# Moving scatters, row requests and the clearing of output banks in a three-stage kernel

**Profile.** One profiled execution on the slowest core, in us unless ns is written; L12 is line 12 of the kernel. 1 busy time (PEld: TensorE's weight loads), 2 busy tenths in 40 slices (PEclk: granted clock), 3 DMA queues, 4 the chain that ended last, 5 costly groups with the idle time before them and its releaser, 6 DMA issues. The chain is left out here.

```text
span 1031.2 us, 17535 instructions
## 1 busy us (share of the span) xinstructions
PE 902.7 (88%) x5555; PEld 792.1 (77%) x5555; DVE 676.2 (66%) x1178; ACT 537.1 (52%) x1059; POOL 483.9 (47%) x289
## 2 busy tenths in 40 slices
PE   3798989854999999999999799899999899999993
PEld 2676777643988878888789578789899798898882
DVE  5889888766344444654434777767677677687672
ACT  2343434221343334343334777687777787777771
POOL 4776969627077255555700322342432432532522
PEclk9788787876999999999999999999999999999997
DMA  7486645335144243344510200010100100100000
GB/s 200 117 246 193 204 134 178 132 106 162 32 152 142 78 154 108 125 139 155 172 61 32 101 1 1 21 41 0 61 0 0 61 0 0 61 0 1 31 1 31
DMA packets 31279, 88.54 MB, mean 86 GB/s; under 512 B 3856, under 2 KB 16240, under 8 KB 31216
## 3 DMA queue, kind: packets, MB, share of 16 engines
q1 hardware_dynamic: 19216, 65.68, 20.9%
q10 hardware_dynamic: 8928, 12.45, 3.7%
q0 software_dynamic: 3072, 9.59, 2.5%
HBM read 70.33 MB, written 17.36 MB: 85 GB/s over the span
## 5 line engine op out<-in xcount | busy, mean ns | idle before, releaser
L428 POOL TENSOR_TENSOR gl<-gg,gh 128x512 fp32r<-128x512 f32 x96 | 135.1, 1407 | 326.3 <-DVE gh L1005 326.2
L1248 PE MATMUL ps<-whi,gh 128*128 128x384 f32 x384 | 132.9, 346 | 21.2 <-DVE xc L1013 11.3
L994 DVE SCALAR_TENSOR_TENSOR am<-tn,yz 128x512 f32<-128x512 f32 x96 | 130.0, 1355 | 18.5 <-ACT yz L646 18.1
L1250 PE MATMUL ps<-whi,gl 128*128 128x384 f32 x384 | 131.6, 343 | 0.0
L1249 PE MATMUL ps<-wlo,gh 128*128 128x384 f32 x384 | 130.6, 340 | 0.0
L1155 PE MATMUL ps<-xh,whi 128*128 (+1 forms) x288 | 116.2, 403 | 5.0 <-DVE gg L1001 4.6
L997 DVE SCALAR_TENSOR_TENSOR am<-am,yz 128x512 f32<-128x512 f32 x96 | 69.1, 720 | 78.2 <-ACT am L626 78.2
L1157 PE MATMUL ps<-xh,wlo 128*128 (+1 forms) x288 | 114.4, 397 | 0.0
L1156 PE MATMUL ps<-xl,whi 128*128 (+1 forms) x288 | 114.4, 397 | 0.0
L380 POOL TENSOR_TENSOR wlo<-raw,whi 128x1536 fp32r<-128x1536 f32 x32 | 111.8, 3495 | 2.7
L626 ACT ACTIVATE am<-am,cst 128x512 f32<-128x512 f32 x96 | 69.4, 723 | 82.8 <-DVE am L994 82.8
(11 more groups left out here) (153 smaller groups left out, 2021.4 us busy)
## 6 DMA issues: line engine op xcount, KB each, us to landing
raw<-in_wall SPq DMA_DIRECT2D x40, 768.0 KB, 4.2
rkb<-in_rk SPq DMA_DIRECT2D x16, 672.0 KB, 5.7
xg<-expert_rows ACTq DMA_DIRECT2D x31, 198.0 KB, 3.1
expert_out<-yo ACTq DMA_DIRECT2D x31, 194.0 KB, 2.4
decay<-in_wdec SPq DMA_DIRECT2D x16, 338.6 KB, 3.6
vt_in<-in_vt SPq DMA_DIRECT2D x16, 336.0 KB, 6.2
xin<-expert_out SPq DMA_DIRECT2D x6, 776.0 KB, 4.4
vb<-in_vv SPq DMA_DIRECT2D x16, 288.0 KB, 4.7
```

Source lines behind the costliest of these rows:

```text
L428: nc.gpsimd.tensor_tensor(gl[:, f % 4], gg[:, :], gh[:, f % 4].bitcast(F32), ALU.subtract).then_inc(s_gl, 1)
L994: nc.vector.scalar_tensor_tensor(out=am[:, par], in0=tn[:, par], scalar=4.0, in1=yz[:, par], op0=ALU.add, op1=ALU.mult).then_inc(s_a, 1)
L1248: pe.matmul(o, high, hi, start=(f == 0), stop=False)
L1250: last = pe.matmul(o, low, hi, start=False, stop=(f == FT2 - 1))
```

**Timings so far.**

| what | value |
|---|---|
| time, median of 3 runs | 1033.89 us (1031.19 to 1038.55) |
| time of the profiled execution | 1033.15 us |
| span of its profile | 1031.2 us |
| mean granted TensorE clock | 0.94 |
| TensorE (PE) busy | 902.7 us, 88% |
| VectorE (DVE) busy | 676.2 us, 66% |
| ScalarE (ACT) busy | 537.1 us, 52% |
| GpSimd (POOL) busy | 483.9 us, 47% |

**Task.**

```python
# stage 1: decayed linear attention, B, H, S, D = 4, 8, 768, 48
for t in range(S):
    cur = einsum('bhd,bhe->bhde', u[None] * kt, vt)
    y[:, :, t] = einsum('bhd,bhde->bhe', rt, state + cur)
    state = wt[:, :, :, None] * state + einsum('bhd,bhe->bhde', kt, vt)
x = y.transpose(0, 2, 1, 3).reshape(3072, 384)
# stage 2: each token to the one expert of 8 with the largest cosine logit
h = maximum(x[mask] @ w1[e], 0.0)             # w1[e]: 384 x 1024
out[mask] = gate_w[mask, None] * (h @ w2[e])  # w2[e]: 1024 x 384
# stage 3: feed-forward, w_in 384 x 2048, w_out 2048 x 384
h = x @ w_in
g = h * tanh(softplus(h))
return g @ w_out
```

**Change tried.** GpSimd issues the scatters of all batches after the products of the last slot, instead of three at a time between the products of later slots. In stage 2 ScalarE asks for the rows of pair p + 2 behind the gate's root of pair p, instead of those of pair p + 1 at the head of pair p, and VectorE makes the low part of the next rows ahead of the gate's root arithmetic. In stage 3 VectorE clears banks 0 and 1 ahead of step 1 of the new block and banks 2 and 3 inside that step, instead of all four after it; GpSimd takes the token column after step 0 and issues one store after each of steps 1 to 4, instead of all four after step 2. At the very end each store waits for its own bank alone. The stage 3 loops of VectorE and GpSimd are written out; those of TensorE and ScalarE stay loops.

```diff
--- before.py
+++ after.py
@@ -394,14 +394,10 @@
                 test(it + 2)
                 receptance(it + 2)
                 product_rk(it + 2)
-            b, k = it // PAIRS - 1, it % PAIRS - 2
-            if 0 <= b and 0 <= k:
-                pool.wait_ge(s_rt, RT_ALL * (b + 1))
-                for t in range(HALF):
-                    scatter(CH * b + HALF * k + t)
-        pool.wait_ge(s_rt, RT_ALL * B)
-        for t in range(CH * (B - 1), NT):
-            scatter(t)
+        for b in range(B):
+            pool.wait_ge(s_rt, RT_ALL * (b + 1))
+            for t in range(CH * b, CH * b + CH):
+                scatter(t)
 
         pool.wait_ge(s_lo, PIECES + 2)
         for k in range(PIECES):
@@ -433,33 +429,31 @@
             passed()
             nc.gpsimd.tensor_copy(tok_i[:, :].unsqueeze(2), xin[:, :, D:D + 1]).then_inc(s_toki, 1)
 
-        def results_out(b, more=True):
+        def token_column(b):
             pool.wait_ge(s_out, 16 * BT * b)
             pool.wait_ge(s_toki, b + 1)
-            passed()
             nc.gpsimd.tensor_copy(tokb[:, :], tok_i[:, :]).then_inc(s_tokb, 1)
-            if more:
+            if b < NB - 1:
                 tokens(b + 1)
+
+        def result_out(b, t):
             pool.wait_ge(s_tokb, b + 1)
-            pool.wait_ge(s_ob, BT * b + 2 * BT)
-            passed()
-            for t in range(BT):
-                nc.gpsimd.indirect_dma_start(
-                    out=out, out_offset=bass.IndirectOffsetOnAxis(ap=tokb[:, t:t + 1], axis=0),
-                    in_=xc[:, D * t:D * t + D], in_offset=None).then_inc(s_out, 16)
+            pool.wait_ge(s_ob, BT * b + BT + t + 1)
+            nc.gpsimd.indirect_dma_start(
+                out=out, out_offset=bass.IndirectOffsetOnAxis(ap=tokb[:, t:t + 1], axis=0),
+                in_=xc[:, D * t:D * t + D], in_offset=None).then_inc(s_out, 16)
 
         tokens(0)
-        for f in range(LEAD):
-            step(0, f)
-        with pool.Fori(0, NB - 1) as b:
-            for f in range(LEAD, FT2):
-                step(b, f)
-            for f in range(LEAD):
-                step(b + 1, f)
-            results_out(b)
-        for f in range(LEAD, FT2):
-            step(NB - 1, f)
-        results_out(NB - 1, False)
+        for m in range(NB * FT2):
+            b, f = m // FT2, m % FT2
+            step(b, f)
+            if b and f == 0:
+                token_column(b - 1)
+            if b and 1 <= f <= BT:
+                result_out(b - 1, f - 1)
+        token_column(NB - 1)
+        for t in range(BT):
+            result_out(NB - 1, t)
         pool.wait_ge(s_out, 16 * NT)
 
 
@@ -544,7 +538,9 @@
 
         def rows_in(p, par):
 
-            if isinstance(p, int) and p == 0:
+            need(act, s_xgt, p - 1)
+            need(act, s_ga, GA * (p - 1))
+            if p == 0:
                 act.dma_start(xg[:, par], xs[0:P, :]).then_inc(s_xg[par], 16)
             else:
                 t = act.value_load(tab[0:1, T_ROW, p:p + 1], min_val=0, max_val=E * N - P)
@@ -594,20 +590,19 @@
         length(0, 0)
         relu(0)
         length_root(0, 0)
+        rows_in(2, 0)
         x_high(1, 1)
         h_high(0)
         for p in range(1, NPAIR):
             par = p % 2
-            act.wait_ge(s_xgt, p)
-            act.wait_ge(s_ga, GA * p)
-            if p + 1 < NPAIR:
-                rows_in(p + 1, 1 - par)
             weigh(p - 1, 1 - par)
             length(p, par)
             if p >= 2:
                 rows_to_memory(p - 2, par)
             relu(p)
             length_root(p, par)
+            if p + 2 < NPAIR:
+                rows_in(p + 2, par)
             if p + 1 < NPAIR:
                 x_high(p + 1, 1 - par)
             h_high(p)
@@ -974,9 +969,9 @@
             par = p % 2
             gate_last(p - 1, 1 - par)
             gate_first(p, par)
-            gate_root(p, par)
             if p + 1 < NPAIR:
                 x_low(p + 1, 1 - par)
+            gate_root(p, par)
             weighted(p - 1, 1 - par)
             h_low(p)
 
@@ -989,13 +984,18 @@
 
         def step(b, f):
             par, m = f % 2, FT2 * b + f
+            done = b - 1 if b and f == 1 else None
             dve.wait_ge(s_sq3, m + 1)
             dve.wait_ge(s_g, m + 3)
             nc.vector.scalar_tensor_tensor(out=am[:, par], in0=tn[:, par], scalar=4.0, in1=yz[:, par],
                                            op0=ALU.add, op1=ALU.mult).then_inc(s_a, 1)
+            if done is not None:
+                result(done, 2)
             dve.wait_ge(s_z, m + 1)
             nc.vector.scalar_tensor_tensor(out=am[:, par], in0=am[:, par], scalar=0.75, in1=yz[:, par],
                                            op0=ALU.add, op1=ALU.mult).then_inc(s_rr, 1)
+            if done is not None:
+                result(done, 3)
             dve.wait_ge(s_rr, m + 3)
             dve.wait_ge(s_gl, m)
             nc.vector.scalar_tensor_tensor(out=gg[:, :], in0=am[:, par], scalar=-0.125, in1=ps[:, HID[f], :],
@@ -1004,13 +1004,12 @@
             dve.wait_ge(s_o2, m + 1)
             nc.vector.tensor_copy(gh[:, f % 4], gg[:, :]).then_inc(s_gh, 1)
 
-        def results(b):
+        def result(b, t):
 
             dve.wait_ge(s_o2, FT2 * (b + 1) + 4)
-            dve.wait_ge(s_xct, 3 * b + (6 if not isinstance(b, int) or b < NB - 1 else 3))
+            dve.wait_ge(s_xct, 3 * b + (6 if b < NB - 1 else 3))
             dve.wait_ge(s_out, 16 * BT * b)
-            for t in range(BT):
-                nc.vector.tensor_scalar(xc[:, D * t:D * t + D], ps[:, 4 + t, 0:D], 8.0, None, ALU.mult).then_inc(s_ob, 1)
+            nc.vector.tensor_scalar(xc[:, D * t:D * t + D], ps[:, 4 + t, 0:D], 8.0, None, ALU.mult).then_inc(s_ob, 1)
 
         def w_out_low(k):
             cols = slice(SLOT[1] + PCOLS * k, SLOT[1] + PCOLS * k + PCOLS)
@@ -1026,18 +1025,16 @@
         for f in range(LEAD):
             step(0, f)
             w_out_low(f + 1)
-        with dve.Fori(0, NB - 1) as b:
-            for f in range(LEAD, FT2):
-                step(b, f)
-                if f - LEAD in TURNS:
-                    x_low2(b + 1, TURNS.index(f - LEAD))
-            for f in range(LEAD - 1):
-                step(b + 1, f)
-            results(b)
-            step(b + 1, LEAD - 1)
-        for f in range(LEAD, FT2):
-            step(NB - 1, f)
-        results(NB - 1)
+        for m in range(LEAD, NB * FT2):
+            b, f = m // FT2, m % FT2
+            if b and f == 1:
+                result(b - 1, 0)
+                result(b - 1, 1)
+            step(b, f)
+            if f - LEAD in TURNS and b < NB - 1:
+                x_low2(b + 1, TURNS.index(f - LEAD))
+        for t in range(BT):
+            result(NB - 1, t)
 
 
     @block.tensor
```

**Outcome.** Change in run time: -4.0%.

The kernel takes 992.72 us (median of four runs, 989.03 to 998.57) against 1034.82 us before: ratio 0.9598, 95% interval 0.9539 to 0.9658. In a later comparison it took 994.75 us against 1032.54 us, ratio 0.9621 (0.9573 to 0.9669).

A forecast was written before the change was run, and what follows sets the result against it. VectorE and TensorE were taken as busy in the recurrence, TensorE nearly throughout the expert stage and held at block changes after it. Gains 3 + 8 + 15 + 4 + 1 = 31 us, less 5, gave 1008 us, range 995 to 1021.

The forecast's parts named there:

- The sum for the block change: Second feed-forward: 15 us from earlier clearings (net 3 us per change), 4 us from spread stores, 1 us at the end.
- The new wait that was forecast: Second feed-forward, block change: the step put back by the clearings makes its low half 1.5 us later, about 1 us waiting.
- the term for the recurrence (stage 1): Recurrence: late scatters remove VectorE's two waits for GpSimd's keys, 5.2 us, 3 us counted; expert stage start not moved by scatters.
- the deduction of 5 us for waits that would come back: Whole kernel: some of the 31 us gain will turn into other waits, so 5 us are taken off.
- The term for the expert rows: Expert stage: rows asked one pair earlier land in time; 9.8 us of TensorE's waits can go, 8 us counted.

**Why the prediction was too cautious, and where the 40 us come from.**

**The main cause is the block change of the second feed-forward, 18 to 19 of the 38 to 42 us.** Here VectorE has to clear the four output banks of the old block before TensorE can start the new block's second products, and GpSimd has to issue four stores between its subtractions, each of which makes the low half of one step's values for TensorE. The prediction's sum for this part was 20 us (15 for earlier clearings, 4 for spread stores, 1 at the end). With the old block change put back alone the kernel took 1012.58 us against 994.75 us, 17.8 us more, and this stage took 478.7 us in place of 459.6. With both parts of the new block change a block keeps TensorE busy for 69.04 of its 69.04 us at a granted clock of 1.00. Before, a block took 72.4 to 72.7 us: TensorE idled 2.04 us until VectorE had cleared the output banks, and lost either 1.58 us on products at a lower clock or 1.18 us in a wait for the low half. The other two parts of the change gave less: with the row requests put back alone the kernel took about 9.9 us more, with the scatters put back alone 8.0 us more. The three put back one at a time add up to 35.7 us; the whole change gained 37.8 us beside the first of these runs and 42.1 us in the first comparison.

**The sum for the block change was right; that its two parts work one by one was not.** They were counted as separate waits: early clearings take the wait for the banks, spread stores take 4 of the 9.9 us for the low half. Of those 9.9 us only 2.4 stood at block changes. With the early clearings alone (four stores still in a row) the stage took 479.6 us and the kernel 0.9776 of the time before; with the spread stores alone 483.1 us and 0.9894; with both 459.6 us and 0.9621. Each hold stood behind the other. With early clearings alone TensorE reached the step whose low half GpSimd had not made yet, because it was issuing four stores for 5.0 us, and waited there 2.7 us per change. Before, it had already been held 2 to 3 us at the banks at every change, and met this second hold at two of five changes, for 1.18 us each; at the other three the products behind the first wait ran at the lower clock, and none was met. With the spread stores alone TensorE waited 3.02 us or more for the banks at every change. Removing either hold alone gave nothing in this stage, removing both gave 19 us.

**The new wait that was forecast did not come.** The step that the early clearings push back was to get its low half too late by 1 us. At the first change it got it at 645.64 us and TensorE took it at 645.70 us, without a wait: the third clearing fits into the time in which VectorE waits for ScalarE anyway (it ran from 640.80 to 641.35 us, ScalarE's operation ended at 641.64 us), and only the fourth stands in the way, with 0.55 us.

**The step that failed is the term for the recurrence (stage 1).** It held that only VectorE's named waits for GpSimd's keys could go, 5.2 us, and counted 3 of them without a reason. What it said of the order held: the 18 scatters ran from 181.98 to 205.38 us, and GpSimd then still waited 11.88 us for the last positions. But the positions themselves came earlier by more than was counted. With the scatters put back between the products alone the kernel took 1002.77 us against 994.75 us, 8.0 us more, and the last positions came at 223.6 in place of 214.8 us. Two things were under-read. The scatters had been put at 1.27 us each, but at the four places where they stood between products three of them held GpSimd for 3.7, 5.1, 3.6 and 6.8 us, two single scatters taking 2.49 and 4.18 us. And with the scatters back VectorE's waits for the keys were 6.4 us, against none in two traces of the changed kernel, so nearly the whole of the named wait went and not 3 us of it. That GpSimd's time counts without any traffic was shown by filling the same places with plain clears of a scratch tile, 14.3 us in all: 997.64 us, 2.9 us more than the changed kernel, with VectorE waiting for the keys again (4.9 us). The scatters held GpSimd 4.8 us longer than the clears; that this and not their traffic is the rest of the 8.0 us is argued, not shown. How the 8.0 us divide between VectorE's 6.4 us of waits and the granted clock stays open: with the same stage 1 code the last positions came between 210.1 and 218.5 us in six traces, all of them ahead of the 223.6 us.

**The second step that failed is the deduction of 5 us for waits that would come back.** No row stood behind it. The only new wait of size is 3.1 us in stage 2 with no releaser shown, and that stage's gain was measured with it.

**The term for the expert rows was right.** Of the 9.8 us in which TensorE waited for rows of the expert stage (stage 2) 8 us were counted. With rows asked for one pair ahead again the kernel took 0.9717 of the time before against 0.9621, about 9.9 us, and the stage took 307.4 us in place of 298.0 and 299.2. The order of two operations on VectorE was changed back in the same run, so their share is not known.

With 8 us in place of 3 for stage 1 and nothing taken off, the forecast would have been 1034 - 36 = 998 us, 3 to 5 us above the measured times.

**What to carry to other kernels.**

Where the trace shows two waits one behind the other at the same place (here a bank to be cleared, then an engine busy with stores), price them as one chain: either one taken away alone may move the whole time to the other, and a part that alone measures as useless or harmful may be half of the gain. Count what an engine does out of turn by its measured spans at the very places, the longest ones included, against the slack it has until its next consumer; here two runs fit 11 us of free GpSimd time with every microsecond beyond them costing one, which is an estimate and not a measured curve. Take a deduction off a sum only for a wait that can be named.

**What the runs showed of the hardware that was not expected.**

A scatter on GpSimd took 0.96 or 0.97 us in most places of stage 1, but not where it started inside certain operations of VectorE. In the kernel before, the slowest one ran beside two VectorE operations that read two operands from SBUF:

```profile
172.90 1.76 DVE L731 TENSOR_TENSOR_SCAN pp<-decay,scan 112x774 f32<-112x774 f32 x1
172.96 4.18 POOL L373 DMA_INDIRECT expert_rows<-x_all,pos_i  x1 [0.30 <-issue]
...
174.58 1.73 DVE L833 TENSOR_TENSOR wlo<-raw,whi 128x1536 fp32r<-128x1536 f32 x1
```

It ended at 177.14 us, 0.83 us after the second of them; the one of 2.49 us ended 0.78 us after a scan. The other runs show that this is no accident. Two scatters of the run with the four stores in a row:

```profile
198.77 1.76 DVE L828 TENSOR_TENSOR wlo<-raw,whi 128x1536 fp32r<-128x1536 f32 x1 [0.83 <-ACT whi L521]
199.79 1.59 POOL L373 DMA_INDIRECT expert_rows<-x_all,pos_i  x1 [0.30 <-issue]
200.90 1.76 DVE L828 TENSOR_TENSOR wlo<-raw,whi 128x1536 fp32r<-128x1536 f32 x1 [0.37 <-ACT whi L521]
201.68 1.82 POOL L373 DMA_INDIRECT expert_rows<-x_all,pos_i  x1 [0.30 <-issue]
```

They end 0.85 and 0.84 us after the subtraction in which they began. In the nine traces 16 scatters began inside such a subtraction, at different points of it, and took 1.44 to 2.58 us; 15 of them ended 0.84 or 0.85 us after it and one 1.02 us. A scatter that began 0.26 us ahead of one (198.51 us, same run) took the usual 0.97 us. No run takes the subtraction away, so this is read from the traces and not tried by itself. The Trainium skill, SBUF — State Buffer, section "SBUF: two separate sides", says that VectorE and GpSimd share a port pair that one of them holds for a whole instruction; the section "Who interferes with whom" infers that a plain two-operand operation does not hold up the making of descriptors, and these 16 spans speak against that.

The same sharing shows in stage 3, where VectorE's first operation of a step also reads two operands from SBUF. It took 0.68 us where GpSimd was idle. Where it started inside GpSimd's subtraction of about 1.3 us, it took 1.07, 1.40, 1.57 and 1.66 us with 0.51, 0.86, 1.03 and 1.11 us of that subtraction left, that is 0.68 us plus what was left less 0.12 to 0.14 us. Where VectorE's began just ahead (647.40 against 647.47 us in the changed kernel), it took 0.69 us and GpSimd's 1.78 us. By that rule of the skill the later starter waits for the holder, and the trace agrees.

Idle time on TensorE could cost more than itself, but not every time. In the kernel before, behind the waits for the banks that ended at 660, 733 and 950 us, TensorE's products fell to 0.52 or 0.53 us in place of 0.34 for some 3 us (granted clock 0.50 from 732.76 to 735.76 us), 1.58 us in the block shown. Behind the waits of 2.04 us that ended at 805 and 878 us the products stayed at 0.34 us and the clock at 1.00. In the changed kernel, without the wait, the granted clock of a whole block was 1.00. A block of the kernel before took about the same time either way (72.66 and 72.35 us), because where the products stayed fast TensorE met a wait of 1.18 us for the low half.
